# Combined weights made in three stages one unit apart, and the first block's result turned during the ranking steps

**Profile.** One profiled execution on the slowest core, in us unless ns is written; L12 is line 12 of the kernel. 1 busy time (PEld: TensorE's weight loads), 2 busy tenths in 40 slices (PEclk: granted clock), 3 DMA queues, 4 the chain that ended last, 5 costly groups with the idle time before them and its releaser, 6 DMA issues.

```text
span 662.4 us, 11700 instructions
## 1 busy us (share of the span) xinstructions
PE 604.0 (91%) x4332; PEld 496.6 (75%) x4332; DVE 521.9 (79%) x1005; ACT 366.9 (55%) x682; POOL 324.2 (49%) x348
## 2 busy tenths in 40 slices
PE   8688699999999999998999997789799998998998
PEld 6555477666788778877777785689688887887896
DVE  6999999999999999999994038874845757646645
ACT  4799677678887787767766346343231332331320
POOL 0045163367695544545455557644645545645431
PEclk8897799999999999999999999899999999998999
DMA  8999562332134212332411042300010110101003
GB/s 283 363 396 353 188 215 62 113 130 72 50 112 150 84 58 78 97 108 93 128 41 37 21 142 77 128 1 0 33 64 32 66 33 1 63 1 33 1 0 143
DMA packets 29975, 67.07 MB, mean 101 GB/s; under 512 B 2784, under 2 KB 7392, under 8 KB 29792
## 3 DMA queue, kind: packets, MB, share of 16 engines
q1 hardware_dynamic: 29776, 66.27, 29.9%
q10 hardware_dynamic: 144, 0.07, 0.0%
HBM read 52.69 MB, written 13.63 MB: 100 GB/s over the span
## 4 chain that ended last, share of the span: by engine, by line
DVE 59%; PE 21%; POOL 9%; issue 8%; ACT 2%; ACTq 0%; DVEq 0%; POOLq 0%
DVE top L981 25%; DVE work L989 23%; POOL q_sum L605 5%; PE ps L1428 3%; PE ps L1430 2%; PE ps L1429 2%; PE ps L1447 2%; PE ps L1449 2%; POOL g_lo L621 2%; PE ps L1448 2%; DVE o_sb L1090 2%; DVE q_lo L1051 1%; POOL m_sb L612 1%; DVE wo_lo L1059 1%; PE ps L1292 1%
## 5 line engine op out<-in xcount | busy, mean ns | idle before, releaser
L981 DVE MAX8 top<-work 128x8 f32<-128x576 f32 x210 | 147.1, 737 | 0.0
L1428 PE MATMUL ps<-y_hi,q_hi 128*128 128x256 f32 (+1 forms) x336 | 101.4, 302 | 8.6 <-DVE g_f L1080 4.1
L989 DVE MATCH_REPLACE8 work<-top,work 128x576 f32<-128x576 f32 x140 | 102.3, 733 | 0.0
L1429 PE MATMUL ps<-y_lo,q_hi 128*128 128x256 f32 (+1 forms) x336 | 100.0, 298 | 0.0
L1430 PE MATMUL ps<-y_hi,q_lo 128*128 128x256 f32 (+1 forms) x336 | 99.9, 297 | 0.0
L905 ACT ACTIVATE m_sb<-ps 128x256 f32<-128x256 f32 (+1 forms) x72 | 27.2, 406 | 106.2 <-PE ps L1430 106.2
L612 POOL TENSOR_TENSOR m_sb<-m_sb 128x256 f32<-128x256 f32 (+1 forms) x24 | 24.3, 1011 | 105.4 <-ACT m_sb L905 105.4
L1428 PEld LDWEIGHTS ps<-y_hi,q_hi 128*128 128x128 f32 x336 | 64.4, 192 | 12.2 <-ACT m_sb L905 5.5
L684 ACT ACTIVATE p_sb<-s_sb,ends 128x576 f32<-128x576 f32 x72 | 55.4, 781 | 24.6 <-POOL span L505 24.4
L502 POOL TENSOR_SCALAR ends<-top 128x4 f32<-128x4 f32 x36 | 7.1, 198 | 123.8 <-DVE top L981 108.8
L1253 PE MATMUL ps<-win_hi,xT_parts 128*128 128x512 f32 x144 | 60.5, 420 | 5.6 <-issue 3.2
(11 more groups left out here) (128 smaller groups left out, 1611.6 us busy)
## 6 DMA issues: line engine op xcount, KB each, us to landing
v_sb<-in_v SPq DMA_DIRECT2D x36, 320.0 KB, 2.9
s_dram<-keep_sb SPq DMA_DIRECT2D x16, 576.0 KB, 5.6
s_sb<-s_dram SPq DMA_DIRECT2D x16, 576.0 KB, 3.9
k_sb<-in_kT SPq DMA_DIRECT2D x23, 288.0 KB, 3.2
w_raw<-in_w_ab SPq DMA_DIRECT2D x12, 512.0 KB, 3.6
win_raw<-in_w_in SPq DMA_DIRECT2D x4, 1024.0 KB, 8.2
wout_raw<-in_w_out SPq DMA_DIRECT2D x4, 1024.0 KB, 9.7
wo_sum<-in_w_o SPq DMA_DIRECT2D x12, 256.0 KB, 3.6
```

Of the source, the lines that this page charges most:

```text
L981: largest = nc.vector.max(top32[:, pair.par, c, 8 * r:8 * r + 8], work[:, c, :] if r else s_sb[:, pair.slot, c, :])
L989: nc.vector.match_replace(work[:, c, :], top32[:, pair.par, c, 8 * r:8 * r + 8], work[:, c, :] if r else s_sb[:, pair.slot, c, :], -3.0e38)\
L1428: nc.tensor.matmul(place, w_hi, t_hi, start=opens and k == 0, stop=False, skip_group_check=True)
L1429: nc.tensor.matmul(place, w_hi, t_lo, start=False, stop=False, skip_group_check=True)
```

**Starting point.**

| what | value |
|---|---|
| time, median of 3 (range) | 664.28 us (663.48 to 664.33) |
| profiled execution: its own time, span | 664.36 us, 662.4 us |
| busy, whole span | PE 604.0 us (91%), DVE 521.9 (79%), ACT 366.9 (55%), POOL 324.2 (49%) |
| busy from 100 to 200 us | PE 100.00 us, DVE 100.00 us |
| busy from 200 to 300 us | PE 96.89 us, DVE 100.00 us |
| ranking ends (last MAX8 on DVE) | about 354 us |
| last `down` of the first block ends, units begin | about 419 us |
| mean granted TensorE clock | 0.974 of full speed |

**Task.**

```python
B, H, S, D = 2, 8, 576, 64; d_model, d_ff1, d_ff2 = 512, 2048, 1536       # 1152 tokens
scores = scale * np.matmul(q, k.transpose(0, 1, 3, 2))
kth = np.partition(scores, -32, axis=-1)[..., -32:-31]
scores = np.where(scores >= kth, scores, -1e9)
attn = softmax(scores)
x = merge_heads(np.matmul(attn, v))
h = x @ w_in
x = (np.maximum(h, 0.0) + alpha * np.minimum(h, 0.0)) @ w_out             # first block
out = ((x @ w_a) * (x @ w_b)) @ w_out2                                    # second block
```

**Patch.** Combined weights: the sums (POOL), the high parts (ACT) and the low parts (DVE) of a column block are put in the programs of three successive units, where they were in one. The copies of the second output weight are split over two units in the same way.

The result of the first block: for tiles 0 to 6 TensorE turns `ytok` in the ranking step after it was evicted, ACT copies the turned tile back into `ytok`, and it is stored turned in DRAM; after the ranking it is loaded straight into place (pieces of 128 elements), without transposes. Tiles 7 and 8 are turned later, as before. The activation sums of the first half move from POOL to DVE. The orders of ACT, DVE and TensorE at the change of block are rewritten, `mix(0)` now ahead of `lo_of_y(1, 5)`.

```diff
 Q_SLOT = {1: 0, 3: 1, 4: 2, 6: 3, 7: 4, 2: 5, 5: 6}
 SUM_ORDER = ((2, 1, 5, 6, 7), (5, 2, 1, 6, 7))
-PART_ORDER = ((3, 2, 1, 5, 4, 6, 7), (3, 5, 2, 1, 4, 6, 7))
+PART_ORDER = ((3, 4, 2, 1, 5, 6, 7), (3, 5, 4, 2, 1, 6, 7))
 RAWS, WOS, QS = 3, 4, 3
-Q_AT = {3: 3} | {2 * f - 4: f for f in range(4, FC2)}
-WO_AT = {4 * (f // 2) + 1 + f % 2: f for f in range(FC2)}
-O_AFTER = {3: [(0, 0), (0, 1)], 4: [(0, 2), (0, 3)], 5: [(0, 4), (0, 5)], 6: [(0, 6), (0, 7), (0, 8)]}
+Q_SUM_AT = {4: 3, 5: 4, 6: 5} | {2 * f - 4: f for f in range(6, FC2)}
+Q_HI_AT = {5: 3, 6: 4, 7: 5} | {2 * f - 3: f for f in range(6, FC2)}
+Q_LO_AT = {5: 3, 7: 4, 8: 5} | {2 * f - 2: f for f in range(6, FC2)}
+WO_HI_AT = {2 * f - f % 2: f for f in range(2, FC2)}
+WO_LO_AT = {2 * f - f % 2 + 1: f for f in range(2, FC2)}
+O_AFTER = {3: [(0, 0), (0, 1)], 4: [(0, 2), (0, 3)], 5: [(0, 4), (0, 5), (0, 6)], 6: [(0, 7), (0, 8)]}
 for _g in range(1, GROUPS - 1):
     O_AFTER |= {4 * _g + 3: [(_g, 0), (_g, 1)], 4 * _g + 4: [(_g, 2), (_g, 3), (_g, 4)],
...
-Y_RING = 2
+EARLY = 7
...
-    y_dram = nc.dram_tensor("y_dram", (TOKENS, DM), f32, kind="Internal").ap()
+    y_dram = nc.dram_tensor("y_dram", (EARLY, P, DC, P), f32, kind="Internal").ap()
...
+        def y_turn(i):
+            return y_evict(i - 1)
...
-        TURNED_INTO = (0, 1, 2, 0, 1, 2, 0, 1, GT)
+        LATE_BANK = {EARLY: 0, EARLY + 1: GT}
+        Y_TILES = (slice(0, 4), slice(4, EARLY))
...
             def save_y(tile):
-                sp.wait_ge(acc_out, tile + 1)
-                sp.dma_start(y_dram[tile * P:(tile + 1) * P, :], ytok[:, :]).then_inc(y_saved[tile], 16)
-
-            def load_y(t):
-                sp.wait_ge(y_saved[t], 16)
-                if t >= Y_RING:
-                    sp.wait_ge(y_turned, t - Y_RING + 1)
-                sp.dma_start(y3[:, t % Y_RING, :], y_dram[t * P:(t + 1) * P, :]).then_inc(y_in[t], 16)
+                sp.wait_ge(yT_out, tile + 1)
+                sp.dma_start(y_dram[tile].rearrange("p k n -> p (k n)"), ytok[:, :]).then_inc(y_saved[tile], 16)
+
+            def load_y(cb):
+                tiles = Y_TILES[cb]
+                for tile in range(tiles.start, tiles.stop):
+                    sp.wait_ge(y_saved[tile], 16)
+                for k in range(DC):
+                    place = yT[cb][:, k, 0:(tiles.stop - tiles.start) * P].rearrange("p (j n) -> p j n", n=P)
+                    sp.dma_start(place, y_dram[tiles, :, k, :].rearrange("j p n -> p j n")).then_inc(y_in[cb], 16)
...
-            def sum_of_y(m):
-                one, two, sign = y_terms(0, m)
-                nc.gpsimd.tensor_tensor(y_sum[0][:, m - 1, :, :], one, two, sign).then_inc(y_summed[0], 1)
...
-            pool.wait_ge(yT_out, 4)
-            for m in SUM_ORDER[0]:
-                sum_of_y(m)
             sums_of_q(0)
...
             for u in range(1, len(UNITS)):
                 differences(u)
                 lo_of_g2(u - 1)
-                if u - 1 in Q_AT:
-                    sums_of_q(Q_AT[u - 1])
+                if u in Q_SUM_AT:
+                    sums_of_q(Q_SUM_AT[u])
             lo_of_g2(len(UNITS) - 1)
...
+            def evict_yT(tile):
+                act.wait_ge(y_turned, tile + 1)
+                if tile < EARLY:
+                    nc.scalar.activation(ytok[:, :], ps[:, GT, :], ACT.Copy).then_inc(yT_out, 1)
+                else:
+                    n = tile - Y_TILES[1].start
+                    nc.scalar.activation(yT[1][:, :, n * P:(n + 1) * P],
+                                         ps[:, LATE_BANK[tile], :].rearrange("p (k n) -> p k n", k=DC),
+                                         ACT.Copy).then_inc(yT_out, 1)
...
                 if chain is not None:
                     mask(chain, 0)
+                if y_turn(i) is not None:
+                    evict_yT(y_turn(i))
                 if finished is not None and finished.hp % 2:
...
-            evict_yT(0)
-            evict_yT(1)
+            hi_of_y(0, 3)
+            hi_of_y(0, 4)
+            hi_of_y(0, 2)
+            hi_of_y(0, 1)
             evict_y(TILES - 2)
             parts_of_g(LAST_UP + 1)
-            evict_yT(2)
-            evict_yT(3)
-            hi_of_y(0, 3)
-            parts_of_g(LAST_UP + 2)
-            hi_of_y(0, 2)
-            hi_of_y(0, 1)
-            evict_yT(4)
-            evict_yT(5)
             hi_of_y(0, 5)
-            parts_of_g(LAST_UP + 3)
-            hi_of_y(0, 4)
-            evict_yT(6)
             hi_of_y(0, 6)
             hi_of_y(0, 7)
+            parts_of_g(LAST_UP + 2)
+            evict_yT(EARLY)
+            parts_of_g(LAST_UP + 3)
             hi_of_q(0)
             parts_of_g(LAST_SEQ)
-            evict_yT(7)
+            hi_of_y(1, 3)
             hi_of_q(1)
-            hi_of_y(1, 3)
             evict_y(TILES - 1)
             hi_of_q(2)
+            keep_products(0)
+            evict_yT(TILES - 1)
             hi_of_y(1, 5)
-            keep_products(0)
-            evict_yT(8)
-            hi_of_wo(0)
+            hi_of_y(1, 4)
             keep_products(1)
+            hi_of_g2(0)
             hi_of_y(1, 2)
             hi_of_y(1, 1)
-            hi_of_y(1, 4)
-            hi_of_g2(0)
+            hi_of_wo(0)
             hi_of_y(1, 6)
+            hi_of_y(1, 7)
             hi_of_wo(1)
-            hi_of_y(1, 7)
             for u in range(2, len(UNITS)):
                 keep_products(u)
                 hi_of_g2(u - 1)
-                if u - 1 in Q_AT:
-                    hi_of_q(Q_AT[u - 1])
-                if u in WO_AT and WO_AT[u] >= 2:
-                    hi_of_wo(WO_AT[u])
+                if u in Q_HI_AT:
+                    hi_of_q(Q_HI_AT[u])
+                if u in WO_HI_AT:
+                    hi_of_wo(WO_HI_AT[u])
             hi_of_g2(len(UNITS) - 1)
...
+            for m in SUM_ORDER[0]:
+                sum_of_y(0, m)
+            lo_of_y(0, 3)
+            lo_of_y(0, 4)
+            lo_of_y(0, 2)
+            lo_of_y(0, 1)
             slope_and_sum(LAST_UP + 1)
             lo_of_g(LAST_UP + 1)
-            slope_and_sum(LAST_UP + 2)
-            lo_of_y(0, 3)
-            lo_of_g(LAST_UP + 2)
-            lo_of_y(0, 2)
-            lo_of_y(0, 1)
-            slope_and_sum(LAST_UP + 3)
             lo_of_y(0, 5)
-            lo_of_g(LAST_UP + 3)
-            lo_of_y(0, 4)
-            slope_and_sum(LAST_SEQ)
             lo_of_y(0, 6)
             lo_of_y(0, 7)
+            slope_and_sum(LAST_UP + 2)
+            lo_of_g(LAST_UP + 2)
+            slope_and_sum(LAST_UP + 3)
+            lo_of_g(LAST_UP + 3)
+            slope_and_sum(LAST_SEQ)
             lo_of_q(0)
             lo_of_g(LAST_SEQ)
+            sum_of_y(1, 5)
+            lo_of_y(1, 3)
             lo_of_q(1)
-            lo_of_y(1, 3)
-            sum_of_y(5)
             lo_of_q(2)
+            mix(0)
             lo_of_y(1, 5)
-            mix(0)
-            sum_of_y(2)
-            sum_of_y(1)
-            lo_of_wo(0)
+            sum_of_y(1, 2)
+            sum_of_y(1, 1)
+            lo_of_y(1, 4)
+            mix(1)
             lo_of_y(1, 2)
             lo_of_y(1, 1)
-            mix(1)
-            lo_of_y(1, 4)
+            lo_of_wo(0)
             lo_of_y(1, 6)
+            lo_of_y(1, 7)
             lo_of_wo(1)
-            lo_of_y(1, 7)
             for u in range(2, len(UNITS)):
                 mix(u)
-                if u - 1 in Q_AT:
-                    lo_of_q(Q_AT[u - 1])
-                if u in WO_AT and WO_AT[u] >= 2:
-                    lo_of_wo(WO_AT[u])
+                if u in Q_LO_AT:
+                    lo_of_q(Q_LO_AT[u])
+                if u in WO_LO_AT:
+                    lo_of_wo(WO_LO_AT[u])
                 for g, t in O_AFTER.get(u, []):
...
+                    if QUADS < seq <= LAST_UP and seq % QUADS == 1:
+                        pe.wait_ge(yT_out, seq // QUADS)
...
+            def turn_y(tile):
+                pe.wait_ge(acc_out, tile + 1)
+                if tile == EARLY:
+                    pe.wait_ge(copied, 2 * len(DIRECT_PAIRS))
+                else:
+                    pe.wait_ge(ghi_done, min(QUADS * tile + QUADS + 1, LAST_SEQ + 1))
+                for k in range(DC):
+                    done = nc.tensor.transpose(ps[:, LATE_BANK.get(tile, GT), k * P:(k + 1) * P],
+                                               ytok[:, k * P:(k + 1) * P], ident[:, :])
+                done.then_inc(y_turned, 1)
...
                 if output is not None:
                     turn(output, 0)
+                if y_turn(i) is not None:
+                    turn_y(y_turn(i))
                 if finished is not None:
                     times_v(finished)
...
-                    pe.wait_ge(yT_out, TILES - 1)
+                    pe.wait_ge(yT_out, EARLY + 1)
...
             up(LAST_UP + 1)
-            turn_y(0)
-            turn_y(1)
             down(LAST_UP)
             turn_g(LAST_UP + 1)
-            turn_y(2)
-            turn_y(3)
             up(LAST_UP + 2)
```

(50 more changed lines are left out.)

**Forecast.** The prediction took TensorE to bound the kernel behind the ranking, with its idle pieces and work at the change of block to win: 7 + 2.5 + 1.2 + 2 + 0.5 = about 13 us, so 651 us, between 645.5 and 658.

**Effect.** Run time went down by 1.1%.

| | before | after |
|---|---|---|
| median | 664.31 us (663.48 to 664.40, 4 runs) | 656.66 us (654.67 to 657.97, 4 runs) |
| ratio, 95% interval | | 0.9885 (0.9853 to 0.9917) |
| profiled execution, its span | 664.36 us, 662.4 us | 657.90 us, 656.1 us |
| PE, DVE, ACT, POOL busy | 604.0, 521.9, 366.9, 324.2 us | 602.1, 525.4, 369.0, 326.7 us |

The kernel is 7.65 us faster by the medians.

What follows compares the result with a forecast made beforehand.

Steps and rivals of the forecast that it cites:

- the new schedule of the units: Over all units: with the three weight stages a unit apart, DVE's wait on ACT goes and TensorE idles less; 7 us.
- TensorE's waits for freed banks: In the units: TensorE waits 8.5 and 4.0 us for DVE's output sums, held behind a low part waiting on ACT.
- The idle time of TensorE from 500 to 600 us: In the units: TensorE's 9.3 us idle in this stretch should become about 5 us.
- The waits that stay behind low parts: Units with three output tiles, and units 5 and 7: the low part stays ahead of the sums, 1.5 to 2 us each.
- 6.2 us for the change of block: Between the blocks: gains from transposes, last low part, first mix and clock, 2.5 + 1.2 + 2 + 0.5 us.
- the transposes taken out: Seven tiles' transposes, about 3 us, move into ranking steps where DVE sets the pace; 2.5 us net won.
- the shorter wait: Change of block: TensorE's 3.73 us wait for the last low part shrinks by 1 to 1.5 us, counted as 1.2.
- the first mix: Change of block: the 2.19 us low part of y ahead of the first mix leaves its path; 2 us.
- 0.5 for the clock: TensorE's clock: shorter gaps may bring back part of it, half a microsecond.
- The way to the other side: Ranking steps lengthen by over 1 us each, y loads come late, q low parts block sums: about 668 us; slower 0.04.

**Why the prediction was right, and where its sum was not.**

The prediction was 651 us, 13 us less, in a range of 645.5 to 658; measured are 656.66 us against 664.31, 7.65 us less, 1.3 us inside the end of the range. The direction and the place of the gain, the units, were right; the sum was too large by 5 to 6 us.

**The main cause of the measured gain: the new schedule of the units, with the three stages of the weights one unit apart.** The prediction gave it 7 us. Alone, in the kernel before, it gave 5.8 us (658.98 against 664.80 us, ratio 0.9911); taken out of the changed kernel it cost 8.8 us (ratio 1.0018 for 0.9885, 665.14 us).

**The size was met by another way than the one told.** The prediction's way was TensorE's waits for freed banks: DVE's output sums stood behind a low part that waited for ACT. DVE's 32.0 us of waits for the high part of q did go, but TensorE's waits for the output sums fell only from 12.5 to 11.7 us, as the low part itself still stands ahead of three sums (with the sums put first, the three waits of 2.44 us are gone). What went wholly are TensorE's five waits for ACT's copies of the products, 3.2 us. In the kernel before ACT waited up to 6.9 us, 50.0 us in all, for POOL's sums of weights, and copied the products only behind the high parts of these. Both waits are gone in the two profiled kernels with the new units and there in the two with the old ones. Together with the sums that is 4.0 of the 5.0 us that the stretch from mix(2) to mix(23) became shorter (204.5 and 199.5 us). So part of the 7 us was right by luck. The idle time of TensorE from 500 to 600 us, to shrink from 9.3 to about 5 us, shrank to 6.5.

**The waits that stay behind low parts were seen, but priced without the clock.** The prediction left 1.5 to 2 us for each unit where the low part of q still stands ahead of three output sums. TensorE waits 2.44 us there in units 8, 12 and 16 (3.28 us in unit 5, 0.52 before unit 8), and at two of the three places the profiled execution then shows a granted clock of 0.79 over 8 us, another 1.7 us. With the sums put ahead of the low parts from unit 8 on, four units took 34.88 us instead of 39.17, and the kernel 648.42 us. Measured from one unit's combining on DVE to another's, units 8 to 16 took 78.3 us before and 78.2 after; the gain came from units 2 to 8 (58.5 and 55.3 us) and from units 16 to 20 (41.5 and 37.7), where the execution before had a half-clock stretch and the one after had none, and 2.1 us of it went again in units 20 to 23 (26.2 and 28.3).

**The step that failed: 6.2 us for the change of block** (2.5 for the transposes taken out, 1.2 for the shorter wait, 2 for the first mix, the combining of unit 0 on DVE, and 0.5 for the clock). With that change alone the kernel took 665.14 us, 1.2 us more than before; on top of the new units it brought 1.7 us, within the intervals. Term by term:

- The transposes cost nothing in the ranking steps: from the first MAX8 to the end of the last one both kernels took 348.0 us. They did leave the change of block. But DVE's five activation sums, which came in there, ran beside POOL and stretched its operations from 1.27 or 1.28 to as much as 1.85 us; TensorE's two waits on POOL went from 0.60 and 0.65 to 1.48 and 1.11 us. With the five sums moved behind the leaky-slope step they were back at 0.62 and 0.66 us, which is worth 0.8 to 1.3 us at the first mix. In two profiled executions, the changed kernel's among them, a stretch of half clock followed and took about 2 us more; in three others with the same orders it did not come.
- The wait for the last low part shrank from 3.73 to 2.37 us, as forecast.
- The first mix did come 3.6 us earlier, 2.9 us counted from the end of the ranking, and 4.5 to 5.1 us earlier in the three executions without that half clock. But its 2 us were not taken away: the low part of y that stood ahead of it now stands behind it on the same engine (1.33 us there), and the sums behind it ran slower (2.64 for 1.55 us). From mix(0) to mix(2) DVE needed 14.09 us before and 16.29 after, and 16.28 to 16.33 in three more runs with these orders of DVE's work. DVE is busy 29.59 of the 32 us from 408 to 440 us, without a gap from 420.3 us on, and the next units wait for it. So the changed kernel was ahead by 3.59 us at mix(0) and by 1.39 at mix(2). Putting the second mix earlier within this backlog brought mix(1) 3.6 us forward (1.25 of that were there at mix(0)) and mix(2) only 1.7, and no time (657.13 us). Taking 2.4 us out of the backlog, two low parts of output weights put behind the third mix, shortened TensorE's 3.60 us wait to 1.29 and brought 653.43 us (0.9850 against 0.9887). That shows DVE's backlog as what bounds this stretch. A lead that DVE itself has when the backlog begins is not lost in it: the execution that was 2.02 us ahead of the changed kernel's at mix(0) was 2.00 ahead at mix(3).
- The clock was to give back 0.5 us; in the profiled executions it took 5.1 us more than before (10.2 for 5.1), and it differs from execution to execution (mean granted clock 0.966 to 0.984 in the four of the changed kernel).

The way to the other side, no room for TensorE in the ranking steps, did not come about. The small-piece loads, which begin only when the attention is done, did let DVE stand idle for 16.12 us until 377.14 us. Nothing of TensorE waited for DVE then; but it is why the five sums ran beside POOL. Earlier loads were not tried.

What stays open: how much of the 1.2 us that the change of block costs alone is real; when a wait brings half clock, since the same wait of 2.44 us had it at two places and not at a third; and which part of the units' schedule gave how much, since its stages, the split copies, the output tiles and the order of the loads were changed together. Leaving the transposes alone where they were was not tried.

The Trainium skill, page "SBUF — State Buffer", section "Who interferes with whom", has a DVE instruction with two SBUF inputs contend with a GpSimd instruction that reads SBUF. The trace agrees in kind, and both sides lose: beside POOL a sum of DVE took 6.33 / 5 = 1.27 us, and the shortest in that trace 0.68, while POOL's operations took 1.59 to 1.85 us, and 1.27 to 1.29 with the sums moved away.

**What to carry to other kernels.**

Before an operation is counted as taken out of a path, look where it goes: moved from in front of a step to behind it on an engine that is busy without a gap, it only shifts the wait, and what counts is work taken out of that backlog. Where a stage makes an engine wait, look at everything behind it in that engine's program: here ACT's copies of products, which TensorE waited for, stood behind its wait for POOL. Count waits by length and not by their sum: some of the waits of 2.4 us cost TensorE more than their length. Put what frees a bank (the output sums) ahead of what is only needed units later, but look at the last units, where "later" is the next unit. And before a lead of 2 us between two traces is given to an edit, look at a trace of another kernel whose program is the same up to there.

**What the runs showed of the hardware.**

TensorE's half-clock stretches (1.2 GHz) in the changed kernel's profiled execution lost 10.2 us in six, 1.7 us each. In the runs they followed, among others, waits of 2.85 us (clock 0.79 over 8 us), 3.60 and 2.78 us (0.57 over 4 us). The same wait can be without one: of three waits of 2.44 us in one execution two had it; in the run with the old units three waits of 1.92 to 1.94 us had 0.79, 1.00 and 0.84 over the 8 us around them; and behind two waits of 1.48 and 1.11 us the clock was 0.63 over 4 us, behind 1.42 and 1.11 us at the same place in another run 1.00. From 500 to 550 us in the kernel before, with waits of 0.53 to 0.65 us, it was 1.00. The times of the changed kernel spread from 654.67 to 657.97 us; how much of that is the clock was not measured.

Both DVE and POOL are slower when two-input operations of both run at once: 1.27 for 0.68 us on DVE, up to 1.85 for 1.28 us on POOL, each 128x512 in float32.
